# Attention in front of two dense layers: the first eight units' scores in banks of their own and three units ahead

## The chip, the core and the metric

The kernel runs on one core of one Trainium2 chip. A core has TensorE (PE) for matrix products, VectorE (DVE), ScalarE (ACT) and GpSimd (POOL) for elementwise work, and SyncE (SP), which here only issues DMAs. Results of TensorE go to PSUM, eight banks of 2 KB per partition; all else lies in SBUF. The metric is the device time of one execution in microseconds; lower is better.

## The reference

Chunked attention with memory, then two dense layers with a rational function between:

```python
B, H, S, D = 4, 8, 768, 64;  chunk, left, right, n_mem = 32, 16, 8, 8
for c in range(S // chunk):           # each chunk of 32 queries sees 8 + 56 keys
    k_full = concat(mem_k, k[.., l_start:r_end]);  v_full = concat(mem_v, v[...])
    a = softmax(q_c @ k_full.T / sqrt(D));  out_c = a @ v_full
x = attention as (3072, 512)
y = (sigmoid(x @ w_gate) * (x @ w_val)) @ w_out          # 512 -> 1536 -> 512
h = y @ w_in                                             # 512 -> 2048
g = (a0 + a1*h + a2*h^2 + a3*h^3) / (1 + |b0|*|h| + |b1|*h^2 + 1e-6)
out = g @ w_out2                                         # 2048 -> 512
```

All tensors are float32.

## The kernel before

The tokens are worked on in stages. A **unit** is 128 tokens of one batch element with all 8 heads. Units 0 to 7 (two token tiles of four batch elements) fill `x_raw`, 512 tokens by 512 channels twice; then the first dense layer runs over them in twelve "chains" of seven products (M1 to M7, a Strassen form, on the operands `xop` and `wop`, each split in a high and a low part so that three float32r products make one). Two more such rounds of eight units and twelve chains follow, and then the second dense layer. The units 8 to 23 are woven into dense products; the first eight stand alone at the start, since no dense product can run before there is an x. Only these eight are touched by the change.

One unit goes through the engines so:

- SyncE: `load_qk(g)` (q 256 KB, k 368 KB) waits until the scores of unit g-2 are done, `load_v(g)` (512 KB) until the output of unit g-2 is. There are two slots of each. The order in the queue is written out: qk 0, qk 1, v 0, v 1, first weights, qk 2, qk 3, second weights, v 2, qk 4, v 3, qk 5, v 4, qk 6, v 5, qk 7, v 6, v 7.
- TensorE `scores(g)` (L1211): 64 small products into PSUM `ps_att[g % 2]`.
- VectorE `softmax(g)`: row maxima (L817), subtraction (L820); ScalarE `exp_scores(g)` (L456); VectorE `normalize(g)`: a small memset for units 0 to 3, sum (L835), reciprocal (L837, L839), product (L841).
- TensorE `turn(g)` (L1221) transposes the weights into the same `ps_att[g % 2]`; ScalarE `copy_turned(g)` (L462) copies them out.
- TensorE `weigh_values(g)` (L1235), below called the output of unit g, again into `ps_att[g % 2]`; ScalarE `stage_x(g)` (L472) writes x.

Between these stand `warm_up` fills on TensorE (L1242): products of the identity into a PSUM bank that nobody reads, three at a time. Also between them VectorE and ScalarE split the first weights (`split_w`: L494 on ScalarE, L878 on VectorE) and operands (`split_x`: L484, L870), and VectorE forms operand sums (`token_sum`, T1 to T4: L853, L858, L861, L865). `early_product` brings the first products of chains 0 and 1 in among the last units. `last_operands` prepares the second half of the operands; T2 of the second half (L858, its second execution) comes just behind the output of unit 7 and T1.

Every engine works through its own instructions strictly in the written order; semaphores link them. The order of the units is set by `attention` on each of the three engines, with the extra work put in by `at_start` and `fill_first`. On TensorE it is scores(g+1), turn(g), output(g), so the scores are one unit ahead of the turn; scores(g) wait for stage_x(g-2), since they share its bank.

## Time and profile before

| | us |
|---|---|
| median of 3 runs | 1166.77 |
| lowest and highest run | 1164.51, 4055.05 |
| the profiled execution | 1164.63 |
| its span | 1162.7 |
| TensorE busy | 1148.9 (99%) |
| VectorE busy | 924.5 (80%) |
| ScalarE busy | 750.8 (65%) |

The profile is of one execution. Its span goes from the first to the last instruction on the core; the execution's own time is 1.9 us longer. A busy TensorE counts fills as work, too.

### The profile page before, as it was taken

Reading aid. Unit: us, or ns where it says so; the run is one execution under the profiler, and the core shown is the slowest. Engines: PE = TensorE matmul, PEld = TensorE weight load, DVE = VectorE, ACT = ScalarE, POOL = GpSimd, SP = SyncE. Lnnn points to the kernel's source line nnn. Section 1 sums busy time; section 2 is a strip of 40 time slices with the busy share of each in tenths; the row PEclk is TensorE's granted clock in tenths of the full one; section 3 lists DMA queues with packets and bytes.
Section 4 is the critical chain, followed back from the end, with each engine's and each line's share of the span. In section 5 each row is a group of like instructions: output and inputs, shape, how many; then the busy total and the mean of one; then the engine's idle time right before and its main releaser. Section 6 shows DMA issues by size and latency. Waiting matters only on the chain.

```text
span 1162.7 us, 20841 instructions
## 1 busy us (share of the span) xinstructions
PE 1148.9 (99%) x7962; PEld 946.2 (81%) x7962; DVE 924.5 (80%) x1419; ACT 750.8 (65%) x1224; POOL 122.8 (11%) x150
## 2 busy tenths in 40 slices
PE   8899999999999999999999999999999999999998
PEld 7778887778888777888888888888888888888887
DVE  5886767776676777667667998988988988988987
ACT  3565555465555555555556877877877877877875
POOL 2042230012233001223100000000000000000000
PEclk9999999999999999999999999999999999999999
DMA  7411412642141375323137100200200200200100
GB/s 269 156 64 55 162 55 91 218 157 97 56 161 55 98 223 170 109 81 110 46 124 263 49 1 1 73 1 1 73 0 0 72 0 0 72 0 0 37 1 36
DMA packets 40720, 94.05 MB, mean 81 GB/s; under 512 B 4288, under 2 KB 4288, under 8 KB 40640
## 3 DMA queue, kind: packets, MB, share of 16 engines
q1 hardware_dynamic: 40640, 92.95, 24.0%
q8 instruction: 54, 0.88, 0.3%
q14 instruction: 26, 0.21, 0.1%
HBM read 80.35 MB, written 12.58 MB: 80 GB/s over the span
## 4 chain that ended last, share of the span: by engine, by line
PE 93%; DVE 4%; DMA 1%; issue 1%; ACT 0%; SPq 0%; ACTq 0%; DVEq 0%
PE ps_h L1253 9%; PE ps_h L1255 9%; PE ps_h L1260 9%; PE ps_h L1412 7%; PE ps_h L1416 7%; PE ps_h L1411 7%; PE ps_y L1451 7%; PE ps_y L1449 7%; PE ps_y L1455 7%; PE ps_y L1332 5%; PE ps_y L1337 5%; PE ps_y L1333 4%; PE ps_h L1235 2%; PE ps_h L1211 1%; PE ps_y L1321 1%; PE ps_h L1221 1%
## 5 line engine op out<-in xcount | busy, mean ns | idle before, releaser
L1253 PE MATMUL ps_h<-xop,wop 128*128 128x512 f32 x484 | 188.3, 389 | 0.0
L1255 PE MATMUL ps_h<-xop,wop 128*128 128x512 f32 x484 | 188.3, 389 | 0.0
L1412 PE MATMUL ps_h<-x_split,weights 128*128 128x512 f32 x384 | 149.4, 389 | 0.0
L1411 PE MATMUL ps_h<-x_split,weights 128*128 128x512 f32 x384 | 149.4, 389 | 0.0
L1260 PE MATMUL ps_h<-xop,wop 128*128 128x512 f32 x484 | 149.0, 389 | 0.0
L1451 PE MATMUL ps_y<-weights,hid 128*128 128x512 f32 x360 | 140.0, 389 | 0.0
L1449 PE MATMUL ps_y<-weights,hid 128*128 128x512 f32 x360 | 140.0, 389 | 0.0
L757 ACT ACTIVATE tmp<-ps_h 128x512 f32<-128x512 f32 x96 | 57.2, 596 | 92.4 <-PE ps_h L1416 92.4
L878 DVE TENSOR_TENSOR wop<-rawp,wop 128x448 fp32r<-128x448 f32 x144 | 89.8, 652 | 32.1 <-ACT wop L494 32.1
L899 DVE TENSOR_TENSOR x_raw<-ps_h,probs_t 128x512 f32<-128x512 f32 x70 | 48.1, 687 | 79.8 <-PE ps_h L1260 79.5
L1332 PE MATMUL ps_y<-hid,wout 128*128 128x512 f32 x264 | 105.7, 400 | 0.6 <-DVE stage_h L930 0.3
L1253 PEld LDWEIGHTS ps_h<-xop,wop 128*128 128x128 f32 x484 | 90.9, 188 | 18.9
L1260 PEld LDWEIGHTS ps_h<-xop,wop 128*128 128x128 f32 x484 | 90.9, 188 | 18.9
L1255 PEld LDWEIGHTS ps_h<-xop,wop 128*128 128x128 f32 x484 | 90.9, 188 | 18.8
L1333 PE MATMUL ps_y<-hid,wout 128*128 128x512 f32 x264 | 103.0, 390 | 0.0
L1416 PE MATMUL ps_h<-x_split,weights 128*128 128x512 f32 x384 | 102.6, 389 | 0.0
L1455 PE MATMUL ps_y<-weights,hid 128*128 128x512 f32 x360 | 96.2, 389 | 0.0
L1130 DVE TENSOR_TENSOR tmp<-tmp 128x512 f32<-128x512 f32 x96 | 66.1, 689 | 30.8 <-ACT tmp L760 30.7
L535 ACT ACTIVATE hid<-x_raw 128x512 fp32r<-128x512 f32 x72 | 45.4, 630 | 63.4 <-DVE x_raw L913 63.4
L1411 PEld LDWEIGHTS ps_h<-x_split,weights 128*128 128x128 f32 x384 | 72.1, 188 | 15.0
L1416 PEld LDWEIGHTS ps_h<-x_split,weights 128*128 128x128 f32 x384 | 72.1, 188 | 15.0
L1412 PEld LDWEIGHTS ps_h<-x_split,weights 128*128 128x128 f32 x384 | 72.0, 188 | 14.9
(103 smaller groups left out, 2283.9 us busy)
## 6 DMA issues: line engine op xcount, KB each, us to landing
rawp<-wgv_l SPq DMA_DIRECT2D x36, 512.0 KB, 3.8
oraw<-wo_l SPq DMA_DIRECT2D x72, 256.0 KB, 3.9
unit<-v_l SPq DMA_DIRECT2D x24, 512.0 KB, 4.5
unit<-k_l SPq DMA_DIRECT2D x24, 368.0 KB, 4.4
unit<-q_l SPq DMA_DIRECT2D x24, 256.0 KB, 3.4
x_stage<-y_dram SPq DMA_DIRECT2D x6, 1024.0 KB, 5.6
out<-stage SPq DMA_DIRECT2D x24, 256.0 KB, 2.3
braw<-wb_l SPq DMA_DIRECT2D x11, 512.0 KB, 5.8
```

Source lines behind the costliest of these rows:

```text
L878: nc.vector.tensor_tensor(wop[:, c % 2, 1, cols], rawp[:, c % 2, 256 + 448 * i:256 + 448 * (i + 1)], wop[:, c % 2, 0, cols].bitcast(F32), ...
L1253: nc.tensor.matmul(dst, w_h[k], xop[:, m, 0, k, :], start=first and k == 0, stop=False, skip_group_check=True)
L1255: nc.tensor.matmul(dst, w_l[k], xop[:, m, 0, k, :], start=False, stop=False, skip_group_check=True)
L1260: last = nc.tensor.matmul(dst, w_h[k], xop[:, m, 1, k, :], start=False, stop=k == 1, skip_group_check=True)
L1332: nc.tensor.matmul(ps_y[:, m, :], w_at(0, m), h[0], start=f == 0, stop=False)
L1333: nc.tensor.matmul(ps_y[:, m, :], w_at(1, m), h[0], start=False, stop=False)
L1411: nc.tensor.matmul(dst, lhs(c, 0), x_split[:, 0, c, :], start=(c == 0), stop=False)
L1412: nc.tensor.matmul(dst, lhs(c, 1), x_split[:, 0, c, :], start=False, stop=False)
L1416: last = nc.tensor.matmul(dst, lhs(c, 0), x_split[:, 1, c, :], start=False, stop=(c == KT - 1))
L1449: nc.tensor.matmul(ps_y[:, m, :], hid_b(i, 0)[:, P * m:P * (m + 1)], wb_at(i, 1, 0), start=(i == 0), stop=False)
L1451: nc.tensor.matmul(ps_y[:, m, :], hid_b(i, 0)[:, P * m:P * (m + 1)], wb_at(i, 1, 1), start=False, stop=False)
L1455: nc.tensor.matmul(ps_y[:, m, :], hid_b(i, 1)[:, P * m:P * (m + 1)], wb_at(i, 1, 0), start=False, stop=False)
```

## The change

The first eight units no longer use `attention`, but a `first_attention` written out for each of the three engines.

- The scores of these units go to `ps_first`, in the four banks of `ps_y`, and wait only until the scores of g-2 have been shifted (L820 of before), not for stage_x. The maxima have a tile of their own, `row_maxima`.
- TensorE: turn(g), scores(g+3), output(g), then three fills, which wait for stage_x(g-1) and go into the other unit's bank. Unit 0 has scores 2 and 3 behind turn 0. There are 31 fills instead of 57.
- VectorE: softmax(g+2) behind normalize(g). ScalarE: copy_turned(g), exp_scores(g+2), stage_x(g), with the splits behind stage_x.
- The early products of chain 0 stand behind output 6, as before; the fills' target is `ps_att`.
- SyncE's program is the same.

The diff (empty lines left out):

```diff
@@ -98,6 +98,7 @@
         ident = at("ident", 227328, [P, P])
         row_stats = at("row_stats", 227840, [P, 2, 8])
         coefs = at("coefs", 227904, [P, 16])
+        row_maxima = at("row_maxima", 227968, [P, 2, 8])
         x_split = at("x_split", 0, [P, 2, KT, BLK], F32R)
@@ -112,9 +113,11 @@
         ps_h = ctx.enter_context(nc.psum_tensor("ps_h", [P, 4, 512], F32))
         ps_y = ctx.enter_context(nc.psum_tensor("ps_y", [P, 4, 512], F32))
         ps_att = [ps_h[:, 0:2, 0:256], ps_h[:, 2:4, 0:256]]
+        ps_first = [ps_y[:, 0:2, 0:256], ps_y[:, 2:4, 0:256]]
         probs = [probs_all[:, b, :].rearrange("p (h s k) -> p h s k", h=HP, s=2) for b in range(2)]
         probs_t = [probs_t_all[:, b, :].rearrange("p (h n) -> p h n", h=HP) for b in range(2)]
-        row = [row_stats[:, b].rearrange("p (s h) -> p s h", s=2) for b in range(2)]
+        row, row_max = [[x[:, b].rearrange("p (s h) -> p s h", s=2) for b in range(2)] for x in (row_stats, row_maxima)]
         NQC, NKC, NVC = HP * P, CT * HP * KEYS, CT * HP * D
         q_raw = [unit[:, s, 0:NQC] for s in range(2)]
@@ -604,13 +607,11 @@
                     at(p, 0)
                     if p:
                         stage_x(b - 2)
-                        at(p, 3)
                     copy_turned(a)
                     at(p, 1)
                     exp_scores(b)
                     at(p, 2)
                     stage_x(a)
-                    at(p, 4)
                 copy_turned(first + UNITS - 1)
                 at(UNITS // 2, 0)
                 stage_x(first + UNITS - 1)
@@ -627,35 +628,42 @@
                 between(1)
                 between(2)
-            def at_start(p, place):
-                if (p, place) == (0, 2):
-                    split_w(0, 0)
-                elif (p, place) == (1, 3):
-                    split_w(0, 1)
-                    split_w(0, 2)
-                elif (p, place) == (1, 4):
-                    split_w(0, 3)
-                    split_w(1, 0)
-                elif (p, place) == (2, 3):
-                    split_x(0, B11)
-                    split_w(1, 1)
-                elif (p, place) == (2, 4):
-                    split_x(0, B21)
-                    split_w(1, 2)
-                elif (p, place) == (3, 3):
-                    split_w(1, 3)
-                elif (p, place) == (3, 4):
-                    split_x(0, T2, 0)
-                    split_x(0, T1, 0)
-                    split_x(0, B22, 0)
-                elif (p, place) == (4, 0):
-                    split_x(0, T3, 0)
-                    split_x(0, T4, 0)
+            def first_attention():
+                exp_scores(0)
+                exp_scores(1)
+                for g in range(UNITS):
+                    copy_turned(g)
+                    if g + 2 < UNITS:
+                        exp_scores(g + 2)
+                    if g == UNITS - 1:
+                        split_x(0, T3, 0)
+                        split_x(0, T4, 0)
+                    stage_x(g)
+                    if g == 1:
+                        split_w(0, 0)
+                    elif g == 2:
+                        split_w(0, 1)
+                        split_w(0, 2)
+                    elif g == 3:
+                        split_x(0, B11)
+                        split_w(0, 3)
+                        split_w(1, 0)
+                    elif g == 4:
+                        split_x(0, B21)
+                        split_w(1, 1)
+                    elif g == 5:
+                        split_w(1, 2)
+                        split_w(1, 3)
+                    elif g == 6:
+                        split_x(0, T2, 0)
+                        split_x(0, T1, 0)
+                        split_x(0, B22, 0)
             def between(place):
                 return
-            attention(0, at_start)
+            first_attention()
             last_operands(0, between)
             for s in range(NS - 1):
@@ -664,8 +672,6 @@
                 n, c = piece_of(s, 0, TA - 2), CHAINS * (s + 1) + 1
                 def at_middle(p, place):
-                    if place > 2:
-                        return
                     if p == 0 and place == 0:
                         split_wout(n + 2)
                         split_wout(n + 3)
@@ -812,13 +818,13 @@
         def _(dve):
             def softmax(g):
                 b = g % 2
-                sc = ps_att[b].rearrange("p s (h k) -> p s h k", k=KEYS)
+                sc = (ps_first if g < UNITS else ps_att)[b].rearrange("p s (h k) -> p s h k", k=KEYS)
                 dve.wait_ge(scores_done, g + 1)
-                nc.vector.tensor_reduce(row[b], sc, AX.X, ALU.max).then_inc(max_done, 1)
+                nc.vector.tensor_reduce(row_max[b], sc, AX.X, ALU.max).then_inc(max_done, 1)
                 dve.wait_ge(max_done, g + 1)
                 wait(dve, turned_done, g - 1)
                 nc.vector.tensor_tensor(probs[b].rearrange("p h s k -> p s h k"), sc,
-                                        row[b].unsqueeze(3).to_broadcast([P, 2, HP, KEYS]),
+                                        row_max[b].unsqueeze(3).to_broadcast([P, 2, HP, KEYS]),
                                         ALU.subtract).then_inc(shifted, 1)
             def normalize(g):
@@ -1020,28 +1026,38 @@
                 split_x(s, T3, 1)
                 between(2)
-            def at_start(p, place):
-                if p == 1:
-                    split_w(0, place)
-                elif (p, place) == (2, 0):
-                    split_w(0, 3)
-                elif (p, place) == (2, 1):
-                    split_w(1, 0)
-                elif (p, place) == (2, 2):
-                    split_x(0, B11)
-                elif (p, place) == (3, 0):
-                    split_x(0, B21)
-                elif (p, place) == (3, 1):
-                    split_w(1, 1)
-                    token_sum(0, T1, 0)
-                    token_sum(0, T2, 0)
-                elif (p, place) == (3, 2):
-                    split_w(1, 2)
+            def first_attention():
+                softmax(0)
+                softmax(1)
+                for g in range(UNITS):
+                    normalize(g)
+                    if g == 2:
+                        split_w(0, 0)
+                    elif g == 3:
+                        split_w(0, 1)
+                    elif g == 4:
+                        split_w(0, 3)
+                        split_x(0, B11)
+                    elif g == 5:
+                        split_x(0, B21)
+                    elif g == 6:
+                        token_sum(0, T1, 0)
+                        token_sum(0, T2, 0)
+                        split_w(1, 2)
+                    if g + 2 < UNITS:
+                        softmax(g + 2)
+                    if g == 3:
+                        split_w(0, 2)
+                    elif g == 4:
+                        split_w(1, 0)
+                    elif g == 5:
+                        split_w(1, 1)
             def between(place):
                 return
-            attention(0, at_start)
+            first_attention()
             last_operands(0, between)
             for s in range(NS - 1):
@@ -1194,9 +1210,13 @@
         def _(pe):
             def scores(g):
                 b, s, n = g % 2, g // UNITS, g % UNITS
+                dst = (ps_att if s else ps_first)[b]
                 pe.wait_ge(qk_loaded[b], 32 * (g // 2 + 1))
                 if n >= 2:
-                    pe.wait_ge(x_staged, g - 1)
+                    if s:
+                        pe.wait_ge(x_staged, g - 1)
+                    else:
+                        pe.wait_ge(shifted, g - 1)
                 elif s and n == 0:
                     pe.wait_ge(sig_done, 4 * NQ * s)
                     pe.wait_ge(add_done, 3 * CHAINS * s - 2)
@@ -1209,7 +1229,7 @@
                         window = slice(STEP * chunk_at[c], STEP * chunk_at[c] + KEYS)
                         for e in range(2):
                             last = nc.tensor.matmul(
-                                ps_att[b][CHUNK * c:CHUNK * (c + 1), (e + c) % 2, KEYS * h:KEYS * (h + 1)],
+                                dst[CHUNK * c:CHUNK * (c + 1), (e + c) % 2, KEYS * h:KEYS * (h + 1)],
                                 q_sb[b][D * e:D * (e + 1), h, CHUNK * c:CHUNK * (c + 1)],
                                 k_sb[b][D * e:D * (e + 1), h, window], start=True, stop=True)
                 last.then_inc(scores_done, 1)
@@ -1217,6 +1237,8 @@
             def turn(g):
                 b = g % 2
                 pe.wait_ge(norm_done, g + 1)
+                if g == UNITS - 1:
+                    pe.wait_ge(x_staged, g - 1)
                 for h in range(HP):
                     last = nc.tensor.transpose(ps_att[b][:, h // 2, P * (h % 2):P * (h % 2 + 1)],
                                                probs[b][:, h].rearrange("p s k -> p (s k)"), ident[:])
@@ -1237,9 +1259,9 @@
                                                     start=True, stop=True)
                 last.then_inc(pv_done, 1)
-            def warm_up(products):
+            def warm_up(products, b=0):
                 for _ in range(products):
-                    nc.tensor.matmul(ps_y[:, 3, 0:P], ident[:], ident[:], start=True, stop=True)
+                    nc.tensor.matmul(ps_att[b][:, 0, 0:P], ident[:], ident[:], start=True, stop=True)
             def product(c, m):
@@ -1343,16 +1365,13 @@
                 for p in range(UNITS // 2):
                     a, b = first + 2 * p, first + 2 * p + 1
                     scores(a)
-                    if b == 1:
-                        scores(b)
                     if p:
                         turn(b - 2)
                     fill(p, 0)
                     if p:
                         weigh_values(b - 2)
                     fill(p, 1)
-                    if b > 1:
-                        scores(b)
+                    scores(b)
                     if p == 0:
                         fill(p, 2)
                     turn(a)
@@ -1364,22 +1383,34 @@
                 weigh_values(first + UNITS - 1)
                 fill(UNITS // 2, 1)
-            def fill_first(p, place):
-
-                if (p, place) == (3, 4):
-                    early_product(0, M1)
-                    early_product(0, M2)
-                elif (p, place) == (4, 0):
-                    early_product(1, M1)
-                elif (p, place) == (4, 1):
-                    warm_up(WARM)
-                    early_product(1, M2)
-                elif place != 2:
-                    warm_up(2 * WARM if (p, place) == (0, 1) else WARM)
+            def first_attention():
+                scores(0)
+                warm_up(WARM)
+                scores(1)
+                warm_up(1)
+                for g in range(UNITS):
+                    turn(g)
+                    if g == 0:
+                        scores(2)
+                    if g + 3 < UNITS:
+                        scores(g + 3)
+                    elif g == UNITS - 1:
+                        early_product(1, M1)
+                    weigh_values(g)
+                    if g == UNITS - 2:
+                        early_product(0, M1)
+                        early_product(0, M2)
+                    else:
+                        if g:
+                            pe.wait_ge(x_staged, g)
+                        warm_up(WARM, (g + 1) % 2)
+                early_product(1, M2)
             pe.wait_ge(ident_done, 2)
             warm_up(2 * WARM)
-            attention(0, fill_first)
+            first_attention()
             for s in range(NS):
                 for i in range(NQ):
```

TensorE, from the output of unit 0 to that of unit 1, before. `ps_h` holds `ps_att`, `unit` q, k and v; L1242 is a fill:

```order
L1235 MATMUL ps_h<-probs_t,unit 64x32 [waits v_loaded0,pt_copied]
L1235 MATMUL ps_h<-probs_t,unit 64x32 x31
L1242 MATMUL ps_y<-ident 128x128 x3
L1211 MATMUL ps_h<-unit 32x64 [waits qk_loaded0,x_staged]
L1211 MATMUL ps_h<-unit 32x64 x31
L1221 MATMUL ps_h<-ident,probs 128x128 [waits norm_done]
L1221 MATMUL ps_h<-ident,probs 128x128 x3
L1242 MATMUL ps_y<-ident 128x128 x3
L1235 MATMUL ps_h<-probs_t,unit 64x32 [waits v_loaded1,pt_copied]
```

The same place on TensorE in the changed program (L1231 scores, L1243 turn, L1257 output, L1264 fill):

```order
L1257 MATMUL ps_h<-probs_t,unit 64x32 [waits v_loaded0,pt_copied]
L1257 MATMUL ps_h<-probs_t,unit 64x32 x31
L1264 MATMUL ps_h<-ident 128x128 x3
L1243 MATMUL ps_h<-ident,probs 128x128 [waits norm_done]
L1243 MATMUL ps_h<-ident,probs 128x128 x3
L1231 MATMUL ps_y<-unit 32x64 [waits qk_loaded0,shifted]
L1231 MATMUL ps_y<-unit 32x64 x31
L1257 MATMUL ps_h<-probs_t,unit 64x32 [waits v_loaded1,pt_copied]
```

Between the two outputs stood scores 2, without a fill in front of turn 1; now it is scores 4, directly in front of output 1, and the fill in front of the output is gone.

SyncE's queue behind the second weights in the changed program: v 2, qk 4, v 3, qk 5 (its rows are those of before, but for line numbers):

```order
L271 DMA unit<-v_l 128x1024 [waits pv_done]
L265 DMA unit<-q_l 128x512 [waits scores_done]
L266 DMA unit<-k_l 128x736
L271 DMA unit<-v_l 128x1024 [waits pv_done]
L265 DMA unit<-q_l 128x512 [waits scores_done]
L266 DMA unit<-k_l 128x736
```

Nothing has moved here: `pv_done` of v 2 is the output of unit 0, that of v 3 the output of unit 1; the scores that q 4 and q 5 wait for are those of units 2 and 3.

ScalarE around unit 3, before (L462 copy_turned, L456 exp_scores, L472 stage_x, L484 operand split, L494 weight split):

```order
L462 ACTIVATE probs_t<-ps_h 128x512 [waits pv_done,turned_done]
L456 ACTIVATE probs<-probs 128x512 [waits shifted]
L472 ACTIVATE x_raw<-ps_h 128x4x128 [waits pv_done]
L484 ACTIVATE xop<-x_raw 128x1024 [waits x_staged]
L494 ACTIVATE wop<-rawp 128x448 [waits s_made]
```

And in the changed program, from copy_turned(3) to copy_turned(4):

```order
L465 ACTIVATE probs_t<-ps_h 128x512 [waits pv_done,turned_done]
L459 ACTIVATE probs<-probs 128x512 [waits shifted]
L475 ACTIVATE x_raw<-ps_h 128x4x128 [waits pv_done]
L487 ACTIVATE xop<-x_raw 128x1024 [waits x_staged]
L497 ACTIVATE wop<-rawp 128x448 [waits s_made]
L497 ACTIVATE wop<-rawp 128x448 [waits s_made,raw_loaded1]
L465 ACTIVATE probs_t<-ps_h 128x512 [waits pv_done,turned_done]
```

The exponential between the copy and the output's copy is now that of unit 5, where it was that of unit 4, and one split more stands behind stage_x(3).

## Rows read from the trace of the kernel before

**Rows 1.** Windows, two stretches: busy time and instructions, PEclk granted clock, DMA.

```profile
0.00:120.00 120.00, 111.62 (x1476) 94.25 (x1477) 87.70 (x146) 64.29 (x113) 28.47 (x39) 0.99 0.42 140
...
120.00:240.00 120.00, 119.46 (x1422) 96.39 (x1425) 86.42 (x140) 64.52 (x116) 20.35 (x24) 1.00 0.42 138
```

**Rows 2.** Chain that ended last, 0 to 70 us: start, us, what.

```profile
30.75 1.68 issue
...
53.59 0.70 DVE t_raw L858
...
61.37 0.50 PE ps_y L1253
...
61.86 0.23 PE ps_y L1255
```

**Rows 3.** Timeline of SyncE's queue, 0 to 80 us: start, us, operation.

```profile
6.33 0.45 SPq L263 DMA_DIRECT2D unit<-k_l  x1
...
9.28 0.43 SPq L263 DMA_DIRECT2D unit<-k_l  x1
...
15.78 0.33 SPq L268 DMA_DIRECT2D unit<-v_l  x1
...
17.41 0.35 SPq L262 DMA_DIRECT2D unit<-q_l  x1
...
17.80 0.43 SPq L263 DMA_DIRECT2D unit<-k_l  x1
...
19.89 0.33 SPq L268 DMA_DIRECT2D unit<-v_l  x1
...
21.89 0.60 SPq L263 DMA_DIRECT2D unit<-k_l  x1
...
24.49 0.33 SPq L268 DMA_DIRECT2D unit<-v_l  x1
...
26.50 0.50 SPq L263 DMA_DIRECT2D unit<-k_l  x1
```

**Rows 4.** DMA issues, k of units 2 to 7: KB, us to landing.

```profile
unit<-k_l SPq DMA_DIRECT2D x1, 368.0 KB, 8.2
...
unit<-k_l SPq DMA_DIRECT2D x1, 368.0 KB, 6.8
...
unit<-k_l SPq DMA_DIRECT2D x1, 368.0 KB, 4.0
...
unit<-k_l SPq DMA_DIRECT2D x1, 368.0 KB, 4.3
...
unit<-k_l SPq DMA_DIRECT2D x1, 368.0 KB, 5.0
...
unit<-k_l SPq DMA_DIRECT2D x1, 368.0 KB, 3.2
```

**Rows 5.** Timeline of TensorE, 0 to 80 us: two outputs (L1235), two scores (L1211).

```profile
14.59 1.14 PE L1235 MATMUL ps_h<-probs_t,unit 64*64 64x32 f32 x64
...
16.52 0.86 PE L1211 MATMUL ps_h<-unit 64*32 64x64 f32 x64
...
34.06 1.77 PE L1235 MATMUL ps_h<-probs_t,unit 64*64 64x32 f32 x64
...
37.33 1.34 PE L1211 MATMUL ps_h<-unit 64*32 64x64 f32 x64
```

**Rows 6.** Windows of 1 us, columns as in rows 1.

```profile
31.00:32.00 1.00, 0.00 (x0) 0.00 (x0) 0.00 (x0) 0.34 (x1) 0.00 (x0) 1.00 0.74 241
...
35.00:36.00 1.00, 1.00 (x32) 0.94 (x29) 0.97 (x3) 0.13 (x1) 0.00 (x0) 0.50 0.84 326
```

**Rows 7.** Groups by line, 0 to 80 us: busy us, mean ns, idle before.

```profile
L484 ACT ACTIVATE xop<-x_raw 128x512 fp32r<-128x512 f32 (+1 forms) x10 | 6.8, 710 | 0.4 <-DVE x_raw L861 0.3
...
L820 DVE TENSOR_TENSOR probs<-ps_h,row_stats 128x512 f32<-128x512 f32 x8 | 5.5, 692 | 0.3
...
L462 ACT ACTIVATE probs_t<-ps_h 128x512 f32<-128x512 f32 x8 | 4.8, 597 | 15.8 <-PE ps_h L1221 15.8
```

## The prediction

> **What bounds the kernel now.** I read the windows first, stage by stage: from 120 to 240 us TensorE works 119.5 of 120 us, in the first 120 us 111.6 [rows 1]. So all that an edit of the first eight units can give is some part of 8 us of idle time and of the fills, and what it can take is open: every microsecond by which the dense products start later stays in the total, for behind them no idle time is left that would absorb it. The mark that I follow is the second-half operand sum T2 (L858, at 53.59 us, ending at 54.3); in the chain of waits it stands on the DVE path to the first dense product without a fill around it, at 61.37 us [rows 2]. From that sum on the code is the same before and after, so a shift of it is a shift of the end.
>
> Third, SyncE's queue. The loads of eight units go through two slots and one queue, in the order q and k of unit n, then v of unit n-1. v(n) waits until output n-2 is done. k of unit 4 was issued at 17.80, behind v(2) at 15.78, k(5) at 21.89 behind v(3) at 19.89, k(6) at 26.50 behind v(4) at 24.49 [rows 3]. v(2) left 0.05 us after output 0 ended (14.59 + 1.14) [rows 3, 5]. The landings are 4.0, 4.3 and 5.0 us after the issue of k, so k(4) was in at 21.8, k(5) at 26.2, k(6) at 31.5 [rows 4]. Before, nobody felt this: scores n+1 stand between output n-1 and output n, and their q and k stand behind the output n-3.
>
> **The change, part by part.**
>
> *Scores three ahead.* Scores n+3 now stand on TensorE in front of output n. Their q and k stand on SyncE behind v(n+1), and that waits for output n-1. This closes a loop: output n-1, issue of v, q and k, landing, scores n+3, output n. It holds for n = 1 to 4 (scores 4 to 7). No DMA is moved, but each is now waited for one stage earlier, and behind the waiting scores stand output n, the fill and turn n+1, so ScalarE (stage_x) and VectorE wait too. The length of one round:
>
> - v issue to k landing. In the three rounds of before it is 21.8 - 15.78 = 6.0, 26.2 - 19.89 = 6.3 and 31.5 - 24.49 = 7.0 us, with k issued 2.0 us behind v, because q waited for the scores. Now q and k follow v at once, which is some 0.75 us (v's own issue takes 0.33 us, and k came 0.39 us behind the q of 17.41) [rows 3]. If all of the 1.25 us is saved, 4.8, 5.05 and 5.75, on average 5.2. The lower bound is a k that comes alone, 3.2 us [rows 4], plus 0.75: 4.0; nothing excludes the upper, 7.0. I take 5.2, since v's 512 KB stand before q and k in the same queue.
> - Semaphores, twice: 0.15 us together (0.05 was seen in front of v(2); for the landing I take 0.1).
> - Scores: 0.86 us at the full clock, 1.34 in the stretch around the low one; output: 1.14 and 1.77 [rows 5]. After TensorE had stood idle for 1.7 us [rows 2] the granted clock was 0.50 of full, that is 1.2 GHz, in the windows at 35 us, where at 31 it was 1.00 [rows 6]. Each round now leaves TensorE idle for more than that: of 5.2 us wait, the fill and turn n+1 cover some 1.5 to 2.5. So I take means, 1.15 and 1.4.
>
> One round is 5.2 + 0.15 + 1.15 + 1.4 = 7.9 us. At the full clock throughout it is 5.2 + 0.15 + 0.86 + 1.14 = 7.35.
>
> The Trainium skill (DMA: Bandwidth & Descriptors, "Anatomy of one DMA") splits a transfer into a fixed 2.0 us and bytes over 436 GB/s, given for GpSimd's path. By it the 1136 KB (1.16 MB) of v, q and k take 2.0 + 2.7 = 4.7 us, a round 7.4 and the four rounds 2 us less than in my sum; the rows of k(4) to k(6) lie above that, and the measurement decides.
>
> *Start.* Scores 2 and 3 stand in front of output 0. They wait for their own loads, which go out when scores 0 and 1 are done, as before: k(2) is issued at 6.33 and lands 8.2 us later, at 14.5; k(3) at 9.28 and 6.8 us later, at 16.1 [rows 3, 4]. Scores 3 run from 16.25 to 17.3, output 0 to 18.7. It ended at 15.73 before [rows 5]: 3 us later. That there are four fills between scores 0 and turn 0 instead of nine neither costs nor gains under that wait.
>
> *Four rounds.* Output 4 ends at 18.7 + 4 x 7.9 = 50.3 us. Before it ended at 34.06 + 1.77 = 35.8 [rows 5]. So 14.5 us later.
>
> *Tail, outputs 5 to 7.* No loads of q and k any more. ScalarE has stage_x(4), 0.6, then the two splits that stand behind it: the 1024-wide one some 1.05 (the 512-wide ones pull L484's mean down to 0.71), the weight split some 0.57 [rows 7], so copy_turned(5) starts at 52.4 and output 5 ends at 54.5. VectorE waits for the same ScalarE split (to 52.0), then: its half of the split 1.2, maxima and shift of unit 7 1.4, a weight split 0.55, normalisation of unit 6 1.85 (a full-width pass is 0.69, [rows 7]), to 57.0. Turn 6, copy, output 6: 57.0 + 0.8 + 0.6 + 1.4 = 59.8. Then products M1, M2 of chain 0 (1.4 each at the full clock: six starts 0.23 apart [rows 2]), turn 7, one more product, output 7: 59.8 + 2.8 + 0.7 + 1.4 + 1.4 = 66.1; stage_x 0.6, T1, T2 1.3 to 68.1. The early products are in front of output 7 as before, but before VectorE was the late one there; now TensorE is. At 1.2 GHz the first products take twice as long; with a clock that comes back on the way I add 1.4 us: 69.5. That is 15.2 behind the 54.3 of before.
>
> *The other edits.* Separate banks: the scores wait for the shift of n-2 and not for stage_x; neither comes last in a round. Maxima and exponentials two ahead, with maxima in a tile of their own: the same 8 x 2 passes and 8 exponentials, in the wait for the loads; they would be worth something if VectorE were late. The splits behind outputs: same count; in rounds 1 to 4 they lie under the wait for loads, but the weight splits let rawp free later, so the first big weight loads of the chain go out later by the same shift; they are not missed until then. Fills: 3 per unit as against 6, some 0.9 us each, all in waits. The turn 7 wait for stage_x of unit 5: done long before. Each of these at nothing; bound for all together -1 to +1 us. A stall as the 1.68 us of "issue" at 30.75 [rows 2], where nothing visible was missing, can fall into the load wait (gain of up to 1.7) or into a scores-output stretch (no gain). I give 1 us for stalls of this kind in the new place: +16 in all.
>
> **Sum.** The profiled execution took 1164.6 us, 1.9 more than its span; with 16 it is 1180.6. The median of the runs lies 2.1 above the profiled one (three runs, one of them far off), so for the median of the changed kernel I take half of that on top: 1181.5.
>
> **Rivals.**
>
> 1. *The loads don't bind, VectorE does.* If landings came in time, the cadence would be VectorE's: 4 full passes and two tiny ones, 3.3 us a unit, plus 0.6 to 1.2 of splits, some 4.2, against (35.8 - 15.7) / 4 = 5.0 from output to output before [rows 5]. Starting from output 0 at 18.2 to 18.7, three later than before, T2 would end at 52.5 with TensorE at the full clock and at 55.5 to 57 with it lower: 2 us faster to 3 slower, 1164 to 1169 us. For it: the two-deep slots are meant for this, and DVE is on the chain of waits [rows 2]. Against it: SyncE's order is unchanged and v(n+1) can't go before output n-1; 4.2 us a round would need a landing 1.5 us after the issue, where the quickest k took 3.2 [rows 4]. It includes the case that the lead has no effect at all.
> 2. *Loads bind, but fast and at the full clock.* The same loop with 4.4 us to landing: a round is 6.5, four are 26.2, output 4 ends at 44.4 (output 0 at 18.2), the tail 17: T2 at 61.4, +7, 1173. It shares the forecast's mechanism, not its price. For it: in the loop v, q and k have the DMA engines nearly to themselves. Against: k(6) had little beside it and took 5.0.
> 3. *Over 2% slower.* The clock stays at 1.2 GHz from the first long wait to the dense products, and the landing is 7.0 as in the third round of before: 4 x (7.0 + 0.15 + 1.34 + 1.77) = 41.0, output 0 at 19.2, tail 19 with early products at half speed: T2 at 79 to 80, +25, 1190 to 1192. It decides from a mean round of over 9.7 us. The Trainium skill (TensorE: Matmul & The Clock Gate, "HAM oscillation") describes this for a kernel whose matmuls wait for a DMA in each tile: every tile starts cold. Here [rows 6] agree that one idle of 1.7 us was enough; no run here yet shows how often it comes.
>
> **How the numbers follow.** The forecast (loop of loads, landing 4.8 to 5.8 behind v, mixed clock, +11 to +21) has 0.72, rival 2 0.10, rival 1 0.10, rival 3 0.08. Its own range is 1176 to 1187. The range for all takes in rival 2 and its unknowns and goes to the edge of rival 3, and leaves out rival 1 and half of rival 3: 1170 to 1190. A time within 2% (about what a measurement of this kernel can tell from no change, 23 us) is 0.9, slower by more 0.09, faster by more 0.01: 23 us would be more than all the idle time there is.
>
> **What would show it.** In the changed kernel's profile: v of unit 2 issued at some 18.7 and v(3), v(4), v(5) each 7 to 8.5 us behind the one before, right after an output; q and k at once behind each; TensorE's idle time before the score matmuls of units 4 to 7 ended by DMA unit<-k_l, 2.5 to 4 us each; output 4 ending near 50; VectorE idle before the row maxima; the granted clock at 0.5 in part of 15 to 60 us; T2 of the second half near 69; the dense part unchanged in length. I am wrong if k lands within 3 us of v's issue, or if the second-half T2 moves and the end doesn't, or if scores 4 find their data there and VectorE has no gap.

## The result: slower by 1.9%, and the profile after

The changed kernel takes 1188.45 us, the median of six runs (1184.36 to 1189.74), the kernel before 1166.83. The ratio is 1.0187, with an interval of 1.0167 to 1.0207, so it is slower by 22 us. The difference is clear of the noise and just under the 2% line. The profiled execution took 1187.7 us with a span of 1185.7, 23.0 longer than before.

On the profile's page of the changed kernel, TensorE is busy for 3 us more than before but for a smaller share, and the granted clock is low at the start (PEclk, in tenths of full speed, 40 slices of the span):

```profile
PE 1152.0 (97%) x7910; PEld 947.9 (80%) x7910; DVE 924.1 (78%) x1419; ACT 750.9 (63%) x1224; POOL 124.0 (10%) x150
...
PEclk7589999999999999999999999999999999999999
```

The mark that the prediction followed, T2 of the second half (VectorE's timeline after; before [rows 2] it began at 53.59):

```profile
76.28 0.69 DVE L864 TENSOR_TENSOR t_raw<-x_raw 128x512 f32<-128x512 f32 x1
```

It is 22.7 us later, the span 23.0 longer. In all the profiles below, the span less this start is 1108 to 1113 us. Of the stage from 120 to 240 us, TensorE is busy throughout (windows; before [rows 1]):

```profile
120.00:240.00 120.00, 120.00 (x1012) 97.86 (x1010) 82.16 (x131) 63.79 (x116) 25.61 (x30) 1.00 0.32 109
```

The dense part neither lost nor gave back anything; the whole loss lies in the first eight units. SyncE's queue there, against [rows 3]:

```profile
19.35 0.33 SPq L271 DMA_DIRECT2D unit<-v_l  x1
19.72 0.43 SPq L265 DMA_DIRECT2D unit<-q_l  x1
20.19 0.43 SPq L266 DMA_DIRECT2D unit<-k_l  x1
29.14 0.33 SPq L271 DMA_DIRECT2D unit<-v_l  x1
...
39.44 0.33 SPq L271 DMA_DIRECT2D unit<-v_l  x1
...
49.51 0.33 SPq L271 DMA_DIRECT2D unit<-v_l  x1
...
59.77 5.42 SPq L271 DMA_DIRECT2D unit<-v_l  x2
```

Each v goes out at the end of an output (outputs 0, 1, 2, 3, 4), with q and k at once behind it. From v to v it is 9.8, 10.3, 10.1 and 10.3 us. Before, it was 4.1, 4.6, 4.7 and 6.7. One round, in the chain of waits (start, us, what):

```profile
20.19 4.43 DMA unit<-k_l
...
24.75 1.17 PE ps_y L1231 x61
25.93 1.84 PE ps_h L1257 x58
27.77 0.89 issue
28.66 0.47 PE ps_h L1257 x6
29.14 0.33 SPq L271
...
54.09 0.70 DVE probs L826
...
54.93 1.17 PE ps_y L1231 x59
```

The loop is seen whole: v, q and k issued, k landing 4.4 us after its issue, scores 4, output 1, the next v. Inside output 1 there is 0.89 us of "issue". In the fourth round VectorE's shift of unit 5 (54.09 + 0.70 = 54.79) is the last thing that scores 7 wait for; k(7), issued at 50.35, landed 4.4 us later, only some hundredths of a microsecond before it. So three rounds are set by the landing of k, and in the fourth VectorE, behind ScalarE's splits, was as late.

TensorE's timeline, turn 0, output 0, scores 4 to 7 and output 5 (against [rows 5]):

```profile
12.17 1.12 PE L1243 MATMUL ps_h<-ident,probs 128*128 128x128 f32 x4 [3.11 <-DVE probs L847]
...
17.36 1.93 PE L1257 MATMUL ps_h<-probs_t,unit 64*64 64x32 f32 x64
...
24.75 1.17 PE L1231 MATMUL ps_y<-unit 64*32 64x64 f32 x64 [3.04 <-DMA unit<-k_l]
...
34.82 1.17 PE L1231 MATMUL ps_y<-unit 64*32 64x64 f32 x64 [3.30 <-DMA unit<-k_l]
...
45.15 1.18 PE L1231 MATMUL ps_y<-unit 64*32 64x64 f32 x64 [3.31 <-DMA unit<-k_l]
...
54.93 1.17 PE L1231 MATMUL ps_y<-unit 64*32 64x64 f32 x64 [3.03 <-DVE probs L826]
...
62.88 1.93 PE L1257 MATMUL ps_h<-probs_t,unit 64*64 64x32 f32 x64 [0.73 <-issue]
```

Three of the scores wait 3.0 to 3.3 us for unit<-k_l, and all run at 1.17 us where [rows 5] has 0.86. Outputs without a pause inside take 1.93 us. Windows (columns as in [rows 1]), against [rows 6]:

```profile
22.00:32.00 10.00, 5.88 (x138) 5.13 (x138) 3.99 (x9) 2.48 (x5) 0.00 (x0) 0.50 0.36 125
...
42.00:52.00 10.00, 5.88 (x138) 5.14 (x138) 3.13 (x7) 3.56 (x6) 0.00 (x0) 0.50 0.36 122
...
62.00:72.00 10.00, 8.53 (x153) 7.39 (x153) 9.72 (x19) 5.51 (x10) 0.00 (x0) 0.76 0.60 199
```

The granted clock is 0.50 of full, 1.2 GHz, from 12.2 until 66.8 us, with TensorE busy for 5.6 to 5.9 us of each 10 us from 22 to 62. It fell at turn 0, before the first round, after TensorE had stood idle for 3.1 us. Before, the same level was granted only for 3.4 us, from 34.3 to 37.7, behind the pause of [rows 2].

### The profile page after: what moved, and what is told of

Read it like the earlier page. It is cut to its first block, busy times and chain, and to the rows that moved or that the text cites. A ratio compares the mean times of both kernels' runs of the same rounds, so it can differ in the third digit from the quotient of the medians.

```text
span 1185.7 us, 20738 instructions
## 1 busy us (share of the span) xinstructions
PE 1152.0 (97%) x7910; PEld 947.9 (80%) x7910; DVE 924.1 (78%) x1419; ACT 750.9 (63%) x1224; POOL 124.0 (10%) x150
## 4 chain that ended last, share of the span: by engine, by line
PE 93%; DMA 3%; DVE 2%; issue 1%; ACT 0%; SPq 0%; ACTq 0%; DVEq 0%
PE ps_h L1277 9%; PE ps_h L1275 9%; PE ps_h L1282 9%; PE ps_h L1443 7%; PE ps_h L1442 7%; PE ps_h L1447 7%; PE ps_y L1482 7%; PE ps_y L1480 7%; PE ps_y L1486 7%; PE ps_y L1354 5%; PE ps_y L1359 5%; PE ps_y L1355 4%; PE ps_h L1257 3%; DMA unit<-k_l 2%; PE ps_y L1343 1%; PE ps_h L1231 1%
```

## The experiments

The kernel before was run beside each one. "Mark" is the start of the second-half T2 in the profiled execution (53.6 before, 76.3 after). It varies from one execution to another by some microseconds, as the times do: e6's is 3.3 us later than before's with the same median, and e4's profile is of the slowest of its ten executions (1174.63).

| run | time, us | ratio to before, interval | mark |
|---|---|---|---|
| e1 loads ahead | 1170.28 | 1.0040 (1.0027 to 1.0052) | 58.5 |
| e2 fills in the wait | 1182.49 | 1.0151 (1.0121 to 1.0180) | 70.5 |
| e3 scores behind output | 1175.42 | 1.0079 (1.0052 to 1.0106) | 64.3 |
| e4 loads ahead, more fills | 1169.44 | 1.0030 (1.0013 to 1.0046) | 60.1 |
| e5 e1 with splits later | 1171.13 | 1.0047 (1.0025 to 1.0069) | 58.0 |
| e6 before, short start | 1166.08 | 0.9991 (0.9973 to 1.0008) | 56.9 |
| e7 e3, fills in the gap | 1171.89 | 1.0040 (1.0023 to 1.0058) | 61.1 |
| e8 q, k in front of v | 1182.83 | 1.0135 (1.0097 to 1.0173) | 70.9 |
| e9 all mends | 1170.68 | 1.0041 (1.0025 to 1.0057) | 56.7 |
| e10 e9, nine fills | 1170.25 | 1.0038 (1.0020 to 1.0055) | 59.7 |
| e11 e9, normalize 1 first | 1171.69 | 1.0044 (1.0028 to 1.0060) | 58.6 |
| e12 e1, normalize 1 first | 1171.39 | 1.0039 (1.0024 to 1.0055) | 60.1 |

### e1: undo the order of the loads alone

```diff
-            for g in range(3, UNITS):
-                load_qk(g)
-                if g == 3:
-                    load_raw(1)
-                load_v(g - 1)
-            load_v(UNITS - 1)
+            load_qk(3)
+            load_raw(1)
+            load_qk(4)
+            load_qk(5)
+            load_v(2)
+            load_qk(6)
+            load_v(3)
+            load_qk(7)
+            for g in range(4, UNITS):
+                load_v(g)
```

> The changed kernel with one edit, in SyncE's queue: q and k of units 4 to 7 stand one or two places further ahead (qk 4, qk 5, v 2, qk 6, v 3, qk 7, v 4 to v 7), so that they wait for scores and no longer for an output. TensorE, VectorE and ScalarE are untouched, 31 fills as in the changed kernel. Theory of the load loop: the four rounds of 9.8 to 10.3 us fall to some 4.5 to 5.5, no score of units 4 to 7 waits for unit<-k_l by more than 0.5 us, T2 of the second half comes at 53 to 58 us in place of 76.3, and the time is 1164 to 1170 us. Rival, the thinner fills and the low clock are the cause and the loads only fill the idle time: the rounds stay over 7.5 us, with the granted clock at 0.5, T2 after 66 us, time over 1176 us. Rival, the new order on VectorE and ScalarE (splits behind outputs) is the cause: the same, over 1176 us, with VectorE or ScalarE at the end of the waits.

1170.28 us: 18 of the 22 us are back, with TensorE's, VectorE's and ScalarE's programs untouched. TensorE's timeline, scores 4 to 7, and one piece of an output:

```profile
20.47 1.18 PE L1235 MATMUL ps_y<-unit 64*32 64x64 f32 x64
...
25.35 0.86 PE L1235 MATMUL ps_y<-unit 64*32 64x64 f32 x64
...
29.88 0.86 PE L1235 MATMUL ps_y<-unit 64*32 64x64 f32 x64
...
33.36 0.65 PE L1261 MATMUL ps_h<-probs_t,unit 64*64 64x32 f32 x28 [1.90 <-issue]
...
35.25 0.86 PE L1235 MATMUL ps_y<-unit 64*32 64x64 f32 x64
```

From scores to scores it is 4.9, 4.5 and 5.4 us, and none waits for a load. Both rivals, which expected over 1176 us, fall as the main cause. The mark (VectorE's timeline):

```profile
58.49 0.69 DVE L868 TENSOR_TENSOR t_raw<-x_raw 128x512 f32<-128x512 f32 x1
```

That is just over the 53 to 58 expected, and the 1164 to 1170 us is just missed: some 5 us of loss remain (1170.28 against 1165.46 beside it).

The profile shows where. Output 0 ended at 18.0 (15.7 before), output 4 at 38.4 (35.8 before), and the mark is 4.9 us later. So 2.3 us were lost at the start, next to nothing in the four rounds, and another 2.3 behind output 4. There turn 5 waited 2.4 us for VectorE's weights, and the clock was 0.50 from 42 to 52 us.

### e8: a dose of the same loop

SyncE waits for output n-4, and then issues q, k of unit n in front of v of unit n-2 (the added lines):

```diff
+            for g in range(4, UNITS):
+                sp.wait_ge(pv_done, g - 3)
+                load_qk(g)
+                load_v(g - 2)
```

> The changed kernel with one edit, in SyncE's queue: q and k of unit n stand in front of v of unit n-2, but still wait for the output of unit n-4, so the loop of loads is kept and only v's 512 KB are taken from the way. A dose of the suspected cost: the wait from output to scores falls by v's issue (0.37 us) and its share of the transfer (some 1.2 us), from 5.5 to 4.0 us, each round by 1.5, four rounds by 6 us, time 1181 to 1184 us. Rival, that the landings don't set the rounds: no change, 1187 to 1190 us.

1182.83 us, as expected. TensorE's timeline, scores 4 to 7:

```profile
22.77 1.17 PE L1233 MATMUL ps_y<-unit 64*32 64x64 f32 x64 [1.52 <-DMA unit<-k_l]
...
30.85 1.17 PE L1233 MATMUL ps_y<-unit 64*32 64x64 f32 x64 [1.30 <-DMA unit<-k_l]
...
38.93 1.17 PE L1233 MATMUL ps_y<-unit 64*32 64x64 f32 x64 [1.33 <-DMA unit<-k_l]
...
47.28 1.17 PE L1233 MATMUL ps_y<-unit 64*32 64x64 f32 x64 [1.31 <-DMA unit<-k_l]
```

A round is 8.1, 8.1 and 8.4 us. The q that opens each round was issued at 18.88, 27.17, 35.20 and 43.58 us, so from there to the scores it is 3.7 to 3.9 us, where v, q, k took 5.4 to 5.7. The order of three transfers, with the same bytes behind the same wait, is worth 5.6 us of time. Together with e1 this settles that the landing of k sets the rounds.

### e2: fills in the wait

```diff
                     if g + 3 < UNITS:
+                        if g:
+                            pe.wait_ge(x_staged, g)
+                            warm_up(12, (g + 1) % 2)
                         scores(g + 3)
```

> The changed kernel with one edit, on TensorE: 12 more fills between turn g and scores g+3 for g = 1 to 4, where TensorE stands idle for 3.0 to 3.3 us. SyncE's order is that of the changed kernel. Theory of the load loop: v issue to scores stays 5.4 to 5.7 us, since the fills lie in the wait, and only the clock's share comes back: output 1.9 to 1.14, scores 1.17 to 0.86, so 1.1 us of each of four rounds and 1 to 2 us in the tail; T2 at 69 to 73 us, time 4 to 7 us under that of the changed kernel, 1182 to 1185 us. Rival, the low clock is the cause: nearly all comes back, under 1172 us. If the fills lie too late and push the scores, nothing is gained.

1182.49 us, 6 us back, as expected for the second cost. Windows:

```profile
22.00:52.00 30.00, 22.71 (x638) 21.18 (x637) 14.20 (x28) 9.89 (x17) 0.00 (x0) 1.00 0.37 126
52.00:62.00 10.00, 7.55 (x141) 6.59 (x142) 9.40 (x17) 4.82 (x10) 0.00 (x0) 0.50 0.64 204
```

With 48 more fills the clock was at its full 2.4 GHz in the four rounds; it fell behind them, where the fills ended. The rounds were 8.2, 7.1 and 7.3 us from scores to scores. The wait stayed: from v's issue to the scores it was 6.5, 6.2, 5.1 and 5.3 us, 1 us more in all than in the changed kernel. But the pauses inside outputs 1 to 3 went too, so the 6 us are the clock and these pauses together; this run doesn't part them.

### e3 and e7: the same fills at two places

e3 moves `scores(g + 3)` from in front of `weigh_values(g)` to behind it. e7 is e3 with the three fills of units 0 to 5 moved from behind the scores into the gap between turn g and output g (the added lines):

```diff
+                    elif g < UNITS - 2:
+                        if g:
+                            pe.wait_ge(x_staged, g)
+                        warm_up(WARM, (g + 1) % 2)
                     weigh_values(g)
```

> The changed kernel with one edit, on TensorE: scores g+3 stand behind output g and no longer in front of it; all else, SyncE's queue too, is that of the changed kernel. Theory of the load loop: the landing of k has a whole unit's slack then, two units take one wait of 5.5 us and the work between, so a round is 4.5 to 5.5 us, T2 at 54 to 60 us, time 1166 to 1173 us. Rival, clock and thin fills: the idle time in each unit and with it the low clock stay, time over 1176 us.

> The third experiment's kernel (scores behind the output) with the same number of fills at another place: three between turn g and output g, in the 0.73 us in which TensorE waits for ScalarE's copy, and none behind the scores, for units 0 to 5. In the third experiment the granted clock stayed at 0.5 with TensorE busy for some 80% of a 7.2 us round. Theory (the low clock is the second cost, and the short gaps keep it low): the clock comes up to 1.0 within a few units, rounds fall from 7.2 to 5 us, T2 from 64.3 to 54 to 59 us, time 1165 to 1171 us. Rival, the clock stays low whatever the place of the fills: rounds 7.0 or more, time 1174 to 1178 us.

e3 took 1175.42 us, better than the changed kernel by 13 but not by the 15 or more expected; up to unit 5 its rounds, from output to output, were 5.9 to 7.4 us and not 5. e7 took 1171.89, 3.5 less than e3 and 0.9 over what was expected. Windows from 28 to 58 us, of e3 and then of e7:

```profile
28.00:58.00 30.00, 24.91 (x545) 21.53 (x542) 20.91 (x39) 13.79 (x25) 0.00 (x0) 0.50 0.47 157
```

```profile
28.00:58.00 30.00, 23.65 (x572) 20.65 (x572) 23.02 (x43) 15.45 (x28) 0.00 (x0) 0.71 0.49 162
```

In e3 TensorE was busy for 24.9 of 30 us and had half its clock throughout. In this stretch each unit held a pause of 0.73 us for ScalarE's copy, and three units one of 0.6 to 0.9 us in the scores. In e7, with the same number of fills, both kinds were gone up to unit 5, and the mean clock was 0.71. So the place of a fill counts. Like e2, e7 gives back clock and pauses together. And in e7 every second unit ran into its load again (scores 6, TensorE's timeline), where e3 had no such wait over 0.5 us in its rounds; the clock fell to 0.50 around each:

```profile
36.70 1.17 PE L1231 MATMUL ps_y<-unit 64*32 64x64 f32 x64 [3.50 <-DMA unit<-k_l]
```

### e4, e5, e9 to e12: what of the last 4 us

e4 adds three fills between scores g+3 and output g to e1. e5 is e1 with VectorE's splits behind `softmax(g + 2)`. e9 is e5 with fills on both sides of each output, and with `scores(2); scores(3)` behind output 0; e10 has nine fills in front of turn 0. e11 and e12 put `normalize(1)` in front of `softmax(2)`, on e9 and e1 (the added lines):

```diff
+                normalize(0)
+                normalize(1)
+                softmax(2)
+                for g in range(1, UNITS):
+                    if g > 1:
+                        normalize(g)
```

> SyncE's queue as in the first experiment, and three fills more on TensorE between scores g+3 and output g for g = 1 to 4, as the kernel before had them in front of the output. Theory: VectorE's passes set the cadence of some 4.2 to 4.8 us a unit, and the fills lie beside them; the time is that of the first experiment within 2 us, 1163 to 1169 us. If the low clock matters once the loads are out of the way, this kernel is 2 to 5 us faster than the first.

> The first experiment's kernel (loads ahead) with one more edit, on VectorE: the low halves of the weight and operand splits of units 2 to 5 stand behind softmax g+2 in place of behind normalize g. In the first experiment VectorE still waited 1.9, 2.7 and 2.4 us for ScalarE's split that stands behind stage_x, with the next units' maxima queued behind. Theory (once the loads are out of the way, VectorE's place for the splits costs): those waits no longer hold a softmax, T2 of the second half comes 2 to 4 us earlier than the 58.5 us of the first experiment, time 1166 to 1169 us. Rival, TensorE sets the rounds with its own stalls and the clock: T2 within 1 us of 58.5, time unchanged at 1170 us.

> Loads ahead (first experiment), VectorE's splits behind softmax (fifth), fills of three in front of each output as well as behind it up to unit 6 (as the fourth and seventh), and output 0 in front of scores 2 and 3, whose loads land only at 14.5 and 16 us. Theory: output 0 ends at 15 to 16 us in place of 18.1; no stalls of the issue kind of over 0.7 us inside the outputs, since scores and output no longer stand back to back; rounds of some 4.5 us; T2 at 53 to 57 us, time 1163 to 1168 us, level with the kernel before or up to 2 us faster. If rounds of over 5 us remain with TensorE at 0.5 of its clock, the time is 1168 to 1172 us.

> The kernel of the run beside it with nine fills between scores 0 and turn 0 in place of four, as the kernel before has. Theory: turn 0 goes at 12 to 13 us either way, since its weights are normalised at 12; the clock may come up one or two units earlier; T2 within 2 us of the other, most likely 1 us earlier, time 1163 to 1167 us.

> The ninth kernel (all mends, four fills at the start) with one more edit on VectorE: normalize 1 stands in front of softmax 2. In the ninth, normalize 1 had its exponentials at 11 us but stood behind softmax 2, which waited 5.5 us for the scores of unit 2; turn 1 came at 21.6 us, where the kernel before has it at 17.3. Theory (the order two ahead on VectorE costs at the start, by queueing ready work behind a load): turn 1 at 17 to 19 us, T2 of the second half 2 to 4 us earlier than the ninth's 56.7, time 1165 to 1169 us, 1 to 4 us under the ninth. Rival: the later rounds take it up, T2 within 1 us of 56.7 and the time unchanged at 1170 us.

> The first experiment's kernel (the changed one with loads ahead, no other mend) with the same edit on VectorE: normalize 1 in front of softmax 2. Here turn 1 stands behind output 0 at 18 us on TensorE, so that little of VectorE's wait can show: turn 1 went at 19.5 us in the first experiment, with weights normalised just then. Theory: turn 1 at 19.4 us still, T2 within 1.5 us of 58.5, time 1168 to 1171 us. Rival, that VectorE's start order is what was left of the loss: T2 at 55 us or earlier, time under 1167 us.

All six lie between 1169.4 and 1171.7 us, with overlapping intervals, 4 to 5.4 us above the kernel before. e4 is within 2 us of e1, as expected, and e12 is 0.4 us over its range. e5 went its rival's way; e9, e10 and e11 missed: the late splits, output 0 at 16.4 us in place of 18.0, the fills and the order of normalize 1 each moved a wait in the trace, and none moved the time. In e9 the start was mended (output 0 at 16.4), but output 4 ended only at 40.0, since turn 1 waited until 21.6 for its weights. So e1 and e9 lose about the same at different places. e10's nine fills kept the clock at 1.00 where e9 had 0.50 (12 to 18 us), and the time was the same. In e10 one pause took most of a round (TensorE's timeline, output 1):

```profile
22.18 0.77 PE L1258 MATMUL ps_h<-probs_t,unit 64*64 64x32 f32 x36
26.57 1.06 PE L1258 MATMUL ps_h<-probs_t,unit 64*64 64x32 f32 x28 [3.61 <-issue]
```

No version beat the kernel before.

### e6: the kernel before with four fills at the start

```diff
-                    warm_up(2 * WARM if (p, place) == (0, 1) else WARM)
+                    warm_up({(0, 0): 1, (0, 1): WARM}.get((p, place), WARM))
```

> The kernel before with one edit: four fills in place of nine between scores 1 and turn 0, as the changed kernel has them; scores one unit ahead and all else as before. In the kernel before turn 0 stood behind the fills until 12.8 us, with its weights normalised at 10.2. Theory (fills are cheap in themselves, and those at the start are in the way): output 0 ends 1 to 2.5 us earlier, scores 2 then wait for their load until 14.6 us; T2 1 to 2 us earlier, time 1 to 2 us under the kernel before, if the clock comes up in time. Rival, the fills at the start are what brings the clock up: the granted clock stays at 0.5 until after 20 us, the rounds of units 0 and 1 take 1 to 2 us more each, time 1 to 6 us over the kernel before.

1166.08 against 1166.55 us: no difference. Neither the gain nor the rival's loss came.

## Why the prediction was right, and by how much it was off

The direction and the mechanism were right: SyncE's order, untouched by the diff, turned the lead of the scores into a loop. e1 (the order of the queue alone gives 18 us back) and e8 (its dose) show it. The size was not: the time lies in the range of 1170 to 1190 with 1.5 us to spare and above the forecast's own 1176 to 1187, and the mark moved by 22.7 us where 15.2 was forecast. That the range held is in part luck, since the tail was forecast 1.9 us too long. By terms:

- *Start*: output 0 ended at 19.3, forecast 18.7. Right but for its 1.93 us at 1.2 GHz, where 1.4 was taken. That four fills in place of nine neither cost nor gain was half wrong: turn 0 came behind 3.1 us of idle TensorE, and there the clock fell. With nine fills (e10) it did not, but no time was won by it.
- *v issue to scores*: 5.4, 5.7, 5.7, 5.4 us, forecast 5.35. Right; the four rounds lost 0.8 us to it. That the shift never comes last in a round did not hold in the fourth, by some hundredths.
- *Scores and output*: the mis-sized term. 1.15 + 1.4 was forecast, a mean between two clocks. From the start of the scores to the end of the output it was 4.3 to 4.8 us. The clock was at 1.2 GHz in every round (rival 3's half of the truth), and each output held a pause of 0.9 to 1.45 us, 4.5 us in four rounds, for which the sum had 1 us in all, outside these terms. So four rounds took 40.4 us against 31.6, and about half of the difference is these pauses.
- *Tail*: from the end of output 4 to the end of T2 17.3 us, forecast 19.2. The clock was back at 66.8 us, in front of the first dense products, for which 1.4 us had been added.
- Sum of the misses: 0.6 + 8.8 - 1.9 = 7.5 us, which is 22.7 - 15.2.

Rival 3 had the clock right and the landing wrong (7.0 us; it was 5.2 to 5.6 from v to the landing of k). Its sign, a mean round of over 9.7 us, came (10.1), but through the pauses, which it did not have. Rival 2's 4.4 us from v to the landing was too short; the case named against it, k(6), did have company: v(5) went out at 29.17, while k(6) was in flight. Rival 1 is what e1 made of the kernel, and it was 1 to 6 us too good for it: with the loads out of the way the new order is not faster than the old one. Of e1's 5 us, 2.3 are the later start, which the sum had (3 us). The rest, some 2.5 us behind output 4, falls to the other edits, forecast at nothing with a bound of -1 to +1. Why none of it can be won back isn't explained: the splits' place (e5), the fills (e4, e10), the start (e9) and the order of two steps on VectorE (e11, e12) were each tried and aren't it alone. On VectorE one limit shows in the trace: the shift of unit g+2 writes the buffer that turn g reads, so with two buffers "two ahead" queues it, and normalize g+1 behind it, behind TensorE. It was not tried with three buffers.

The estimate of 4.7 us for v, q and k by the Trainium skill (DMA: Bandwidth & Descriptors, "Anatomy of one DMA", given there for GpSimd's path) lies below every round measured, which took 5.2 to 5.6 us from the issue of v to the landing of k. What the Trainium skill says of kernels whose products wait for a DMA (TensorE: Matmul & The Clock Gate, "HAM oscillation") fits: half clock through all four rounds. With the wait kept and the clock back, 6 us returned (e2), pauses included; with the wait taken away, 18 (e1), and there the clock was back from 21.6 to 42 us by itself. How much of these 18 is clock was not parted.

## What to carry to other kernels

Before work is pulled ahead on one engine, walk its loads back through the DMA queue: a load that stands behind one which waits for an older result closes a loop, and then issue, transfer and landing are paid in each round, here 5.4 to 5.7 us. A queue's order is part of the lead; here a few lines of it were worth 18 us, and the lead itself gained nothing. Idle time beside the loop has a second price, the half clock: here scores and output took 3.1 us in place of 2.0. Fills gave back only part of the loss (6 us in e2, 3.5 in e7 against e3).

## What the runs showed that was not expected

- TensorE pauses inside runs of small products, with no semaphore waited for. The trace has two entries for each of these products: the 64 entries of a unit's scores or output are 32 products (1 and 31 in the program's order ahead of the prediction). In output 1 of the changed kernel the pause is at 27.8 to 28.7 us. In the DMA view of 26 to 28 us, one packet is all there is in it:

```profile
q8 instruction: 1, 0.02, 2.9%
```

The profile calls it an instruction packet (queue 8); it stands at 26.3 us, 1.4 us before the pause. Once in each of the four rounds there is such a pause, each 11 entries earlier than in the round before (58, 47, 36, 25 done), as one would expect if a fixed number of instructions were fetched at a time. In all four, and in the long pauses of e10 (3.6 us) and e11 (3.0 us), which fell while q and k were being loaded, the products went on 2.2 to 2.8 us after the start of the packet. That the fetch causes the pause is inferred from this, and was not tested by itself. Against a simple rule: e4 and e7 have such a packet in each round as well, and pauses of 0.15 us or none, and what makes the difference is open. Fills between scores and output are not enough for it: e9 to e11 have them too, and the kernel before with its fills has a pause of 1.68 us ([rows 2]), e6 four of 0.7 to 2.2 us. Nor did scores directly behind an output bring a pause in e7.
- The same label "issue" also hides a real wait: 0.73 us in front of an output is the time of ScalarE's copy (turn 5 ended at 62.15, the copy ran from 62.19 to 62.79, output 5 began at 62.88). The label only says that the profile found no releaser.
- The granted clock was 0.50 over 30 us of e3 in which TensorE was busy for 24.9 and never idle for more than 0.9 us at a time. In e1 it was 1.00 from 22 to 42 us, with TensorE busy for only 12.5 of the 20 us and idle for up to 2.4 us at a time.
